# Second layer of a fused attention and two-layer kernel: three turns of 512 tokens instead of four of 384

**Trace summary.** How to read it: one execution, slowest core, us unless ns; L and a number is a source line. 1 busy time by engine, 2 the same in 40 slices (tenths; PEclk the granted TensorE clock), 3 DMA queues, 4 the chain that set the end, 5 groups by cost and what they waited for, 6 DMA issues and landing times.

```text
span 629.7 us, 10366 instructions
## 1 busy us (share of the span) xinstructions
PE 622.2 (99%) x3706; PEld 585.1 (93%) x3706; DVE 443.7 (70%) x703; ACT 375.9 (60%) x853; POOL 358.2 (57%) x441
## 2 busy tenths in 40 slices
PE   8999999999999999999999999999999999999997
PEld 6889999999999999999999999998999999999996
DVE  5655656354655656443577789989999799998995
ACT  4755765365544545443222577778877777778884
POOL 6999866022333334330222469887777677767774
PEclk9999999999999999999999999999999999999999
DMA  8785211052021402000343210021001100001001
GB/s 256 241 261 219 109 43 43 1 164 84 1 85 44 142 17 70 18 2 0 134 134 117 87 66 2 0 101 52 1 1 57 58 37 0 1 1 52 1 0 56
DMA packets 28972, 43.36 MB, mean 69 GB/s; under 512 B 4081, under 2 KB 19441, under 8 KB 28401
## 3 DMA queue, kind: packets, MB, share of 16 engines
q1 hardware_dynamic: 28912, 42.61, 20.4%
HBM read 36.31 MB, written 6.29 MB: 68 GB/s over the span
## 4 chain that ended last, share of the span: by engine, by line
PE 96%; ACT 1%; issue 1%; DVE 1%; POOL 0%; DMA 0%; DVEq 0%; ACTq 0%; POOLq 0%; SPq 0%
PE h_ps L1551 27%; PE y_ps L1863 21%; PE y_ps L1563 21%; PE s_ps L1551 11%; PE o_ps L1551 5%; PE o_ps L1681 3%; PE s_ps L1608 2%; PE s_ps L1630 2%; PE s_ps L1604 1%; PE o_ps L1691 1%; PE y_ps L1604 1%; PE y_ps L1651 1%; DMA consts<-in_consts 0%; PE y_ps L1630 0%; PE o_ps L1651 0%
## 5 line engine op out<-in xcount | busy, mean ns | idle before, releaser
L1551 PE MATMUL h_ps<-xT,weights 128*128 128x384 f32 x960 | 190.2, 339 | 0.4 <-DVE sq L1246 0.3
L1551 PEld LDWEIGHTS h_ps<-xT,weights 128*128 128x128 f32 x960 | 167.3, 188 | 3.7 <-issue 2.5
L1563 PE MATMUL y_ps<-hid,weights 128*128 128x384 f32 x768 | 149.7, 338 | 0.0
L1863 PE MATMUL y_ps<-weights,hid 128*128 128x512 f32 x576 | 141.9, 392 | 0.0
L1563 PEld LDWEIGHTS y_ps<-hid,weights 128*128 128x128 f32 x768 | 132.8, 188 | 0.5 <-issue 0.5
L1863 PEld LDWEIGHTS y_ps<-weights,hid 128*128 128x128 f32 x576 | 107.1, 188 | 19.4 <-POOL hid L789 0.3
L880 ACT ACTIVATE sq<-sq 128x384 f32<-128x384 f32 x64 | 33.4, 522 | 105.3 <-DVE sq L1246 105.3
L789 POOL TENSOR_TENSOR hid<-p_buf,hid 128x384 fp32r<-128x384 f32 x63 | 64.2, 1019 | 46.8 <-ACT hid L1109 46.8
L1207 DVE TENSOR_TENSOR hid<-sq,hid 128x384 fp32r<-128x384 f32 x64 | 46.5, 726 | 60.1 <-ACT hid L839 60.1
L1236 DVE RECIPROCAL s_ps<-q_buf 128x384 f32<-128x384 f32 x32 | 81.9, 2561 | 3.3
L780 POOL TENSOR_TENSOR q_buf<-h_abs,q_buf 128x384 f32<-128x384 f32 x64 | 65.5, 1024 | 18.2 <-ACT q_buf L856 15.1
(11 more groups left out here) (148 smaller groups left out, 873.5 us busy)
## 6 DMA issues: line engine op xcount, KB each, us to landing
weights_raw<-in_w_pack SPq DMA_DIRECT2D x32, 512.0 KB, 4.3
bk_raw<-in_k_pack SPq DMA_DIRECT2D x24, 256.0 KB, 3.6
q_pair<-in_q_pack SPq DMA_DIRECT2D x21, 256.0 KB, 3.5
bv<-in_v_pack SPq DMA_DIRECT2D x24, 128.0 KB, 2.6
y_scratch<-xT SPq DMA_DIRECT2D x2, 1536.0 KB, 6.0
xT<-y_scratch SPq DMA_DIRECT2D x2, 1536.0 KB, 6.5
out_y<-out_stage SPq DMA_DIRECT2D x3, 768.0 KB, 3.6
inv_cols<-in_q_pack SPq DMA_DIRECT2D x3, 256.0 KB, 3.4
```

The costliest lines, as they stand in the source:

```text
L1551: ins = nc.tensor.matmul(by_tile(bank), weights[:, i, wp, W_IN, t * P:(t + 1) * P], x_part(parity, xp, t), start=(t == 0 and n == 0), stop ...
L1563: ins = nc.tensor.matmul(y_ps[:, m, 0:NT], weights[:, i, wp, W_OUT, m * P:(m + 1) * P], hid[:, i % 2, gp, :], start=(i == 0 and n == 0), s ...
L1863: ins = nc.tensor.matmul(y_bank(turn, t), hid2[:, i % RING, gp, t * P:(t + 1) * P], weights[:, i, wp, W_OUT, :], start=(i == 0 and n == 0) ...
```

**Starting point.**

| | before |
|---|---|
| time, median of 3 runs | 631.97 us (631.5 to 632.11) |
| profiled execution: its time / its span | 631.54 us / 629.7 us |
| granted TensorE clock | 1.000 |
| TensorE matmul (PE) busy in the span | 622.2 us, 99% |
| VectorE (DVE) busy | 443.7 us, 70% |
| ScalarE (ACT) busy | 375.9 us, 60% |
| GpSimd (POOL) busy | 358.2 us, 57% |
| PE's share of the chain that ended last | 96% |
| in 500 to 550 us: PE / DVE / ACT / POOL busy | 50.0 / 45.0 / 39.65 / 38.06 us |

**Task.**

```python
x = attention(q, k, v)                       # 1536 x 512
h = np.maximum(x @ w_in, 0.0)                # first layer
x = h * h @ w_out
h = x @ w_in2                                # second layer
h2 = h * h
P = a[0] + a[1] * h + a[2] * h2 + a[3] * h2 * h
Q = 1.0 + np.abs(b[0]) * np.abs(h) + np.abs(b[1]) * h2
out = (P / (Q + 1e-06)) @ w_out2
```

**Change tried.** The second layer takes three turns of four tiles (512 tokens), so 48 steps instead of 64. Its buffers are 512 columns wide, each turn uses all four output banks, and a turn's first product into a bank waits for that bank's copy of the turn before. Two more tiles of activations are needed: one slot ahead of the old six lies in the memory of the queries (`q_pair`), one behind them in that of the first layer's features (`hid`). Turn 0 works on block 2 and the first tile of block 0, turn 1 on block 3 and the second tile of block 0, turn 2 on the third tile of block 0 and on block 1; the tiles of blocks 0 and 1 are loaded from the scratch.

```diff
+    RT = 4
+    TURNS = TOKEN_TILES // RT
+    L2_STEPS = TURNS * FT
...
-        xT = sb("xT", [P, 2 * QT, 2, KC, P], F32R)
+        x_mem = ExitStack()
+        x_all = sb("x_all", [P, 2 * QT + 2, 2, KC, P], F32R, x_mem)
+        x_mem.close()
+        q_pair = sb("q_pair", [P, 2, GROUP * P], F32)
+        x_room = sb("x_room", [P, 2 * QT, 2, KC, P], F32R)
+        hid = sb("hid", [P, 2, 2, NT], F32R)
+        xT = x_all[:, 1:2 * QT + 1, :, :, :]
...
-        hid2 = sb("hid2", [P, RING, 2, NT], F32R)
+        hid2 = sb("hid2", [P, RING, 2, RT * P], F32R)
...
-        h_banks = [o_ps[:, 0:NT], s_ps[:, 0, 0:NT], s_ps[:, 1, 0:NT], h_ps[:, 0:NT]]
-
-        def y_bank(turn, t):
-            return y_ps[:, (QT * turn + t) % 4, :]
+        h_banks = [o_ps[:, :], s_ps[:, 0, :], s_ps[:, 1, :], h_ps[:, :]]
...
+        def turn_part(turn, part, c):
+
+            return x_all[:, RT * (turn % 2):RT * (turn % 2) + RT, part, c, :]
...
+            sp.wait_ge(mm1_done, L1_STEPS - FT + 1 + CREDIT)
+            sp.wait_ge(y_stored, 16 + CREDIT)
+            load_tile(0, 0, 0, 0)
             for i in range(FT):
                 load_weights(1, i)
...
+            sp.wait_ge(mm2_done, L1_STEPS + CREDIT)
+            load_tile(1, 2 * QT + 1, 0, 1)
+
+
+            sp.wait_ge(first2_done, FT)
+            load_tile(2, 0, 0, 2)
+            sp.dma_start(x_all[:, 1:QT + 1, :, :, :].rearrange("p j c t n -> p j (c t n)").bitcast(F32),
+                         y_scratch[1].rearrange("p j c t n -> p j (c t n)")).then_inc(y_loaded[2], 16)
...
                 def result(turn, parts):
-                    act.wait_ge(out_stored, turn * 16 + CREDIT)
+                    act.wait_ge(out_stored, 2 * turn * 16 + CREDIT)
                     for t in parts:
-                        if t + 1 < QT:
-                            act.wait_ge(rows_done, turn * (QT - 1) + t + 1)
+                        if t + 1 < RT:
+                            act.wait_ge(rows_done, turn * (RT - 1) + t + 1)
                         else:
                             act.wait_ge(mm2_done, turn * FT + L1_STEPS + FT + CREDIT)
-                        nc.scalar.activation(out_stage[:, t, :], y_bank(turn, t), ACT.Copy).then_inc(out_read, 1)
+                        nc.scalar.activation(out_stage[:, t, :], y_ps[:, t, :], ACT.Copy).then_inc(out_read, 1)
...
-                        more = s - OUT_AT - (turn + 1) * FT if turn + 1 < BLOCKS else 0
-                        if more == -2:
-                            result(turn, [0])
-                        if more == -1:
-                            result(turn, [2])
+                        ends = turn + 1 < TURNS and s == (turn + 1) * FT + OUT_AT - 1
+                        if ends:
+                            result(turn, [0, 1])
                         if s - 1 < LAST:
                             high_part(s - 1, (s - 1) % FT)
                         elif s - 1 == LAST:
                             last_high_parts()
-                        if more == -2:
-                            result(turn, [1])
-                result(BLOCKS - 1, range(QT))
+                        if ends:
+                            result(turn, [2, 3])
+                result(TURNS - 1, range(RT))
...
-                if i == 0 and turn > 1:
-                    pe.wait_ge(y_loaded, 16 * (turn - 1) + CREDIT)
+                if i == 0:
+                    pe.wait_ge(y_loaded[turn], (16, 16, 32)[turn])
...
-                first(i, parity, h_banks[i % RING], first2_done)
+                first(i, lambda part, c: turn_part(turn, part, c), h_banks[i % RING], first2_done)
...
-                    if i == 0 and turn >= 1 and t >= 1:
-                        pe.wait_ge(out_read, QT * (turn - 1) + t + QT)
-                    elif i == 0 and turn >= 2:
-                        pe.wait_ge(out_read, QT * (turn - 1) + QT)
+                    if i == 0 and turn >= 1:
+                        pe.wait_ge(out_read, RT * turn + t + 1)
                     for n, (gp, wp) in enumerate(PASSES):
-                        ins = nc.tensor.matmul(y_bank(turn, t), hid2[:, i % RING, gp, t * P:(t + 1) * P],
+                        ins = nc.tensor.matmul(y_ps[:, t, :], hid2[:, i % RING, gp, t * P:(t + 1) * P],
```

More of the change, by code:

```diff
@@ L38, in build @@
     KT = S // P
+    TOKEN_TILES = B * KT
     KC = DM // P
@@ L45, in build @@
     LAG2 = 4
-    LAST = BLOCKS * FT - 1
-    EARLIER = BLOCKS * FT - 14
+    RT = 4
+    TURNS = TOKEN_TILES // RT
+    L2_STEPS = TURNS * FT
+    LAST = L2_STEPS - 1
+    EARLIER = L2_STEPS - 14
     HALF_S = S // 2
@@ L96, in build @@
         pair_inv = sb("pair_inv", [P, H], F32)
-        hid = sb("hid", [P, 2, 2, NT], F32R)
         sq = sb("sq", [P, 2, NT], F32)
-        q_pair = sb("q_pair", [P, 2, GROUP * P], F32, band)
         bk_raw = sb("bk_raw", [P, H, BAND], F32, band)
@@ L133, in build @@
         general.close()
-        hid2 = sb("hid2", [P, RING, 2, NT], F32R)
[L136 to L140, removed]
+        hid2 = sb("hid2", [P, RING, 2, RT * P], F32R)
+        out_stage = sb("out_stage", [P, RT, DM], F32)
+        h_abs = sb("h_abs", [P, RING, RT * P], F32)
+        h_sb = sb("h_sb", [P, RING, RT * P], F32)
+        q_buf = sb("q_buf", [P, RING, RT * P], F32)
+        p_buf = sb("p_buf", [P, RING, RT * P], F32)
         y_ps = psum("y_ps", [P, 4, 512])
@@ L400, in build @@
         y_stored = sem("y_stored")
-        y_loaded = sem("y_loaded")
+        y_loaded = [sem(f"y_loaded{turn}") for turn in range(TURNS)]
         coef_ready = sem("coef_ready")
@@ L446, in _ @@
         def _(sp):
-            sp.sem_inc(y_loaded, CREDIT)
             sp.dma_start(consts[:, :], consts_in.to_broadcast([P, 10])).then_inc(consts_loaded, 16)
@@ L561, in _, with load_tile, store_tile @@
             two_paths(sp, banded, full)
+            def load_tile(turn, slot, blk, j):
+                sp.dma_start(x_all[:, slot, :, :, :].rearrange("p c t n -> p (c t n)").bitcast(F32),
+                             y_scratch[blk, :, j, :, :, :].rearrange("p c t n -> p (c t n)")).then_inc(y_loaded[turn], 16)
+            def store_tile(t, blk, j):
+                sp.dma_start(out_v[blk, :, j, :], out_stage[:, t, :]).then_inc(out_stored, 16)
+            sp.wait_ge(mm1_done, L1_STEPS - FT + 1 + CREDIT)
@@ L585, in _ @@
-            sp.wait_ge(out_stored, 16 * (BLOCKS - 1 + QT) + CREDIT)
+            sp.wait_ge(mm2_done, L1_STEPS + CREDIT)
[4 more added lines that the diff above has]
+                         y_scratch[1].rearrange("p j c t n -> p j (c t n)")).then_inc(y_loaded[2], 16)
+            sp.wait_ge(out_read, 2 * RT)
+            store_tile(0, 0, 0)
@@ L589, in _ @@
+            sp.dma_start(out_v[2], out_stage[:, 1:RT, :]).then_inc(out_stored, 16)
+            sp.wait_ge(out_read, 3 * RT)
+            store_tile(RT - 1, 0, 1)
+            sp.dma_start(out_v[3], out_stage[:, 0:QT, :]).then_inc(out_stored, 16)
+            for t in range(RT):
+                sp.wait_ge(out_read, RT * TURNS + t + 1)
+                store_tile(t, *((1, t - 1) if t else (0, 2)))
+            sp.wait_ge(out_stored, 16 * (2 * (TURNS - 1) + RT) + CREDIT)
         @block.gpsimd
@@ L802, in second_layer @@
                     weight_high(1, i)
-                for s in range(BLOCKS * FT):
+                for s in range(L2_STEPS):
                     products(s, s % FT)
@@ L812, in second_layer @@
                         late_low(*LATE_PIECES[s])
-                for t in range(QT):
+                for t in range(RT):
                     pool.wait_ge(last_high, t + 1)
@@ L824, in _ @@
                 act.sem_inc(s, CREDIT)
-            act.sem_inc(out_read, QT)
+            act.sem_inc(out_read, RT)
             def hold(s, value):
@@ L1135, in second_layer @@
                     high_part(i - 1, i - 1)
-                for turn in range(BLOCKS):
+                for turn in range(TURNS):
                     for s in range(turn * FT + OUT_AT, (turn + 1) * FT + OUT_AT):
-                        if s < BLOCKS * FT:
+                        if s < L2_STEPS:
                             from_h(s, s % FT)
-                        more = s - OUT_AT - (turn + 1) * FT if turn + 1 < BLOCKS else 0
-                        if more == -2:
-                            result(turn, [0])
-                        if more == -1:
-                            result(turn, [2])
+                        ends = turn + 1 < TURNS and s == (turn + 1) * FT + OUT_AT - 1
+                        if ends:
+                            result(turn, [0, 1])
                         if s - 1 < LAST:
@@ L1523, in last_rational @@
                                                        op1=ALU.mult).then_inc(last_act2, 1)
-                for s in range(2, BLOCKS * FT):
+                for s in range(2, L2_STEPS):
                     if s < LAST:
@@ L1544, in _, with first @@
                                  start=True, stop=True)
-            def first(i, parity, bank, done, before=lambda t: None):
```

(35 more changed lines are left out.)

**Outcome.** The edit saved 0.81% of the run time.

The changed kernel takes 627.09 us (median of 6 runs, 626.83 to 627.32); the kernel before takes 632.08 us (median of 6, 631.5 to 632.53). The ratio is 0.9919, with a 95% interval of 0.9909 to 0.9929: faster by 5.0 us. The forecast was 622.7 us, with a range from 619.5 to 626.0 us. So the direction was right, the gain was about half of what was expected, and the measured time lies 1.1 us above the range. The profiled executions took 631.54 us before, which is among the quickest of the six, and 627.14 us after: 4.4 us apart. What follows accounts for those 4.4 us.

What follows compares the result with a forecast made beforehand. TensorE, without free time in the second layer, was taken to set the end; feature products falling from 138.2 to 128.4 us save 9.8 us, minus 0.5 us for turn boundaries, giving 622.7 us, range 619.5 to 626.0.

Steps and rivals of the forecast that it cites:

- the sum that priced the feature products: Second layer: 768 narrow products at 0.180 us, 138.2 us, become 576 wide at 0.223 us, 128.4 us: 9.8 us less.
- The reason given with it: Second layer's feature products: a narrow one (0.180 us) is paced by its weight load, a wide one (0.223 us) by its columns.
- the other engines keep up: Second layer's steps: VectorE stays just behind TensorE, whose step becomes 5.35 us, as before (3.79 of 4.17).
- the 5.05 us that were allowed: VectorE's three operations in a second-layer step: 3.79 us at 384 columns, at most 4/3 of that, 5.05 us, at 512.
- The wait for the four output banks: Turn boundaries: first output products wait for ScalarE's copies (0.59 us each), costing 0 to 0.5 us at each of two boundaries.
- The end was said to hold: Kernel's end: the last low part (624.46 us before) still comes ahead of the last three products (near 625.1 us before).
- the forecast's 625.1 us: End of the kernel before: the last three of the 45 products start near 625.1 us, after the last low part.

**Why the prediction was right in direction and wrong in size.**

The main cause of the gain is the smaller number of matmuls for the same columns. The feature products of the second layer take 130.7 us in 576 matmuls of 512 columns instead of 134.7 us in 768 matmuls of 384: 4.0 of the 4.4 us between the two profiled executions. Three parts make the 4.0 us.

- Fewer matmuls, 2.6 us. A product costs its columns at 0.0533 us for 128, and about 0.0133 us beside: 0.120 us with 256 columns, 0.1733 us with 384 and 0.2266 us with 512, each among others of its kind. With 192 matmuls less and the same columns in all, 192 x 0.0133 = 2.6 us go. Cutting the wide products of the changed kernel in halves added 576 matmuls with the same columns and cost 8.0 us, 0.0139 us each, nearly the same price.
- No narrow block between wide output blocks, 1.5 us. In the kernel before, twelve narrow products took 2.106 us behind the wide output products; with each feature block done twice, the second took 2.08 us. The blocks of the first layer, which has no wide products, took 2.08 us on the mean. Some 60 times 0.026 us is 1.5 us. What makes the first narrow block dearer is not shown; twelve products with 256 columns behind wide ones paid nothing of the kind (1.43 us).
- In the changed kernel, 0.2 us are lost where its first wide blocks stand among the narrow ones of the first layer: three of them took 2.761 us instead of 2.72, and two narrow blocks right behind wide ones 0.026 us more than 2.08.

Of the rest, 0.4 us are stalls in the first turn of the kernel before, where output products waited, the larger time for GpSimd; the changed kernel does not have them. The forecast had put such waits at nothing. About 0.1 us lies at the end.

**The step that failed** was the sum that priced the feature products: 768 narrow ones at 0.180 us minus 576 wide ones at 0.223 us, 9.8 us. The narrow products took 134.7 us and not 138.2, the wide ones 130.7 us and not 128.4: 3.5 and 2.3 us, together the 5.8 us that did not come. The errors have one main source. The prices were read from the starts of weight loads, where twelve narrow products seemed to take 2.16 us and nine wide ones 2.01 us. But a block's first weight load starts while the last product of the block before is running: it started at 502.54 us and its product at 502.77 us behind a wide product, and at 504.70 and 504.87 us behind a narrow one. So the interval between load starts holds one product of the other kind: 0.229 + 11 x 0.1753 = 2.16 us, and 0.1753 + 8 x 0.229 = 2.01 us, the two numbers that were read. The Trainium skill, in "TensorE: Matmul & The Clock Gate", section "Architectural detail: the array is 16× 32×32, not 1× 128×128", says that TensorE's queue can pull weight loads ahead of matmuls in flight; the trace agrees, with loads 0.17 and 0.23 us ahead of their matmuls.

From the starts of the matmuls, in the same trace, the blocks would have been 2.10 and 2.06 us, and the gain 768 x 0.1753 minus 576 x 0.229 = 2.7 us. That is nearer than 9.8 us, but 1.3 us too little, because a wide output product, at 0.229 us, is dearer than a wide feature product, at 0.2266 us. Why is not shown, and the kernel before had no wide feature product to read.

**The reason given with it fell too.** The forecast said that a narrow product is paced by its weight load and only a wide one by its columns. With twelve products of 256 columns added to each block, each took 0.119 us with a weight load of its own, so a load does not hold a product of 384 columns at 0.175 us. Weight loads busy for 93% of the span before can look like such a bound. But the row of a load is 188 ns long while narrow products followed each other at 173 ns: the rows of loads overlap each other and the products. That the kernel became faster does not speak for the reason given: any fixed cost of a matmul, whatever its source, gives the same direction.

Where the forecast was right:

- TensorE sets the end of the second layer before and after, and after the change the other engines keep up: VectorE's step takes 4.86 us, under the 5.05 us that were allowed, in a TensorE step of 5.47 us.
- The wait for the four output banks was given 0 to 0.5 us at each boundary. It cost nothing: the products of the new turn follow at 2.72 and 2.75 us as elsewhere, and ScalarE's last copy is over some 1.4 us before the fourth bank is needed.
- The end was said to hold, and it does: the last low part is there at 619.01 us, the last three products start at about 620.6 us. (Before, they started at about 624.9 us; the forecast's 625.1 us counted back from the end of the row, which includes the long last product.)

**What to carry to other kernels.**

Price a block of matmuls from matmul start to matmul start; between blocks of different widths, an interval of weight load starts mixes in one product of the neighbour, and an error of 0.005 us in 0.18 us was worth more than half of the gain here, because the gain is a small difference of two large products. Before a price that carries the sum is used, hold it against a stretch of one width alone: the first layer's blocks, 2.08 us for twelve of 384 columns, were in the trace and would have said 0.173 us. Wider moving operands were worth the fixed part of each matmul saved, here 0.013 us. Whether something other than columns sets the price is found out by a run with fewer columns, as here with 256.

**What the runs showed of the hardware.**

At a granted clock of 1.00, which is the 2.4 GHz level, 128 moving columns cost 0.0533 us (0.120, 0.1733 and 0.2266 us a product for 256, 384 and 512), which at 2.4 GHz is one column a cycle, and each matmul with a weight load of its own about 0.0133 us more. Whether the matmul or its load costs that part, the runs do not separate. The Trainium skill, in "TensorE: Matmul & The Clock Gate", section "Back-to-back issue gap", gives N / 2.4 + 2.5 ns for the gap of an isolated matmul with N moving columns. The rate of the columns agrees with these runs; the 13 ns beside them, in a stream of loads and matmuls, are more than the 2.5 ns, and the measurement decides here.

Not expected: a block of twelve products with 384 columns is 0.026 us longer behind products with 512 columns than behind its own kind. The trace places it: the first six products follow each other at 0.170 to 0.185 us, the others at 0.173 us. Wide feature blocks behind narrow ones were longer too, 2.761 instead of 2.72 us, while a wide output product took 0.229 us behind blocks of either width. No run here shows why.
